# Dense products placed between the state steps of a recurrent scan's last turn

### What is the reference?

```python
for t in range(S):
    y[:, :, t] = einsum('bhd,bhde->bhe', r_t, state)
    Sa = einsum('bhde,bhe->bhd', state, a_t)
    state = state * w_t[:, :, None, :] - einsum('bhd,bhe->bhde', Sa, b_t) + einsum('bhd,bhe->bhde', v_t, k_t)
x = y.transpose(0, 2, 1, 3).reshape(3072, 320)
x = ((x @ w_a) * (x @ w_b)) @ w_out                # d_ff 1536
p = domain_probs / (domain_probs.sum(-1) + 1e-9)
out = sum_e p[:, e] * (maximum(x @ w1[e], 0) @ w2[e])   # 4 experts, d_ff 1024
```

### What was edited?

The x of the first tile is loaded in the scan's last turn, together with the A and B weights of six groups, over scan operands that nobody reads any more. PE runs the first products of groups 0 to 3 between the state steps, and the other engines take their parts of these groups. The check of the decays and the repair move ahead of the last turn, and the repair writes a copy of its own. The order of the weight jobs changes, and so does the number of jobs that each group of the first tile hands on. ScalarE, VectorE and GpSimd wait for the last store of the scan's output (`xout`) after the last turn. Tiles are laid out anew in SBUF.

```diff
+F_EARLY = 4
+W_EARLY = 6
+JOBS_EARLY = 2 * W_EARLY
...
-        jobs1 = [(k, f) for f in range(G1) for k in "abo"]
+        jobs1 = [(k, f) for f in range(W_EARLY) for k in "ab"] + [("o", f) for f in range(F_EARLY)]
+        for f in range(W_EARLY, G1):
+            jobs1 += [("a", f), ("b", f), ("o", f + F_EARLY - W_EARLY)]
+        jobs1 += [("o", f) for f in range(G1 + F_EARLY - W_EARLY, G1)]
...
+        def pe_last_turn(pe):
...
+            pe_step(pe, m, w, 2)
+            pe_early(pe, 0, 0)
+            pe_step(pe, m, w, 3)
+            pe_early(pe, 0, 1)
+            pe_step(pe, m, w, 4)
+            pe_early(pe, 1, 0)
+            pe_u(pe, m, 0)
+            pe_step(pe, m, w, 5)
+            pe_early(pe, 1, 1)
...
+            pe_step(pe, m, w, 9)
+            pe_early(pe, 3, 1)
+            pe_rr(pe, m, 0)
+            pe_step(pe, m, w, 10)
+            pe_u(pe, m, 1)
+            pe_sd(pe, m, 1)
+            pe_ut(pe, m, 1)
+            pe_y(pe, m, w, 0)
+            pe_rr(pe, m, 1)
+            pe_y(pe, m, w, 1)
...
+        def pe_early(pe, f, part):
+            if f == 0 and part == 0:
+                pe.wait_ge(d["xh"], 1)
+                pe.wait_ge(d["wlo"], 2)
+                first_product(0, wA[:, 0], 0, range(5))
+                first_product(1, wB[:, 0], 0, range(5))
+            elif f == 0:
+                pe.wait_ge(d["xl"], 1)
+                first_product(0, wA[:, 0], 0, range(5, 8))
+                first_product(1, wB[:, 0], 0, range(5, 8)).then_inc(d["hf"], 1)
+            elif part == 0:
+                pe.wait_ge(d["wlo"], 2 * f + 2)
...
+                first_product((2 * f) % 4, wA[:, f], 0)
+            else:
+                first_product((2 * f + 1) % 4, wB[:, f], 0).then_inc(d["hf"], 1)
...
         def pe_tile1(pe, t, par, fresh):
...
+            for f in range(F_EARLY if fresh else 0, G1):
                 g = G1 * t + f
                 if fresh:
-                    pe.wait_ge(d["wlo"], 3 * f + 2)
...
+                    pe.wait_ge(d["wlo"], pos1[("b", f)] + 1)
...
+        def second_at_fresh(f):
+            return {4: [0, 1], 5: [2], 6: [3, 4]}[f] if f < 7 else [f - LAG]
...
+        def act_last_turn(act):
...
+            act_step(act, m, w, 2)
+            act_split1(act, 0, 0, True)
+            act_job(act, 2, None)
+            act_job(act, 3, None)
+            act_step(act, m, w, 3)
+            act_a(act, 0, 0, True)
+            act_step(act, m, w, 4)
+            act_ab(act, 0, 0, True)
...
+            act_job(act, 10, None)
+            act_job(act, 11, None)
...
         def jobs_start(job):
             def run(f):
-                for i in range(3 * f + JOBS_FIRST, min(3 * f + JOBS_FIRST + 3, NJ1)):
+                at = JOBS_EARLY + 2 + 3 * (f - F_EARLY)
+                for i in range(at, min(at + 3, NJ1)):
                     job(i, None)
             return run
...
         def pool_tile1(pool, t, par, early, split, jobs):
...
+            for f in range(F_EARLY if early else 0, G1):
+                pool_hl(pool, t, f)
                 jobs(f)
                 if f == 4 and split:
                     pool_split1(pool, t + 1, 1 - par)
...
+            scan_over(pool, False)
...
+            for i in range(JOBS_EARLY, JOBS_EARLY + 2):
                 job(i, None)
+            pool.wait_ge(s["xout"], 32 * PAIRS)
             pool_tile1(pool, 0, 0, True, True, jobs_start(job))
...
+        def sp_ahead(sp):
+            front_over(sp)
+            sp.wait_ge(s["flag"], 1)
+            some = sp.value_load(flag[0:1, 0:1], min_val=0, max_val=1)
+            sp_repair(sp, some)
+            for i in range(2):
+                sp_job(sp, i, None)
+            sp_tile(sp, 0, some)
+            for i in range(2, RAWS):
+                sp_job(sp, i, None)
...
+            for i in range(JOBS_EARLY, NJ1):
+                if i == JOBS_EARLY + RAWS:
+                    scan_over(sp)
                 sp_job(sp, i, None)
...
+                if i == JOBS_EARLY + RAWS:
+                    sp_tile(sp, 1, sp_ahead.some)
```

More of the change, by code:

```diff
@@ L119, in build @@
         win, winv = sb(scan, "win", [ER, CN, CK + 1]), sb(scan, "winv", [ER, CN, CK + 1])
+        ones = sb(scan, "ones", [P, CN * (CK + 1)])
+        reset = sb(scan, "reset", [ER, CN, CK + 1])
+        at, kb = each("at", [P, CN, CK]), each("kb", [P, CN, 2, CK])
+        nt, km = sb(scan, "nt", [P, CN, CK]), sb(scan, "km", [P, CN, CK])
+        tt, zs = sb(scan, "tt", [P, CN, CK]), sb(scan, "zs", [P, CN, CK])
+        wn = [sb(scan, f"wn{i}", [P, WCOLS]) for i in range(2)]
+        wjunk = sb(scan, "wjunk", [P, 2, WCOLS])
+        zmc = sb(scan, "zmc", [P, len(SMALL), NG, CK // 2])
+        mu, m1, zm = sb(scan, "mu", [P, P]), sb(scan, "m1", [P, P]), sb(scan, "zm", [P, len(SMALL), 64])
+        identc, m1c = sb(scan, "identc", [P, CK]), sb(scan, "m1c", [P, CK])
+        yt = sb(scan, "yt", [ER, CN, CK])
+        eyes, eye2 = sb(scan, "eyes", [P, 2 * NG, D]), sb(scan, "eye2", [P, ER])
+        masku = sb(scan, "masku", [P, CK])
         wins = [sb(scan, f"wins{i}", [ER, CN, CK + 1]) for i in range(3)]
-        at, kb = each("at", [P, CN, CK]), each("kb", [P, CN, 2, CK])
         kbt, vu = each("kbt", [P, CN, 2, HB]), each("vu", [P, 2, 2, NG, D])
         xr2 = sb(scan, "xr2", [P, CN, 2 * D])
-        nt, km = sb(scan, "nt", [P, CN, CK]), sb(scan, "km", [P, CN, CK])
-        tt, zs = sb(scan, "tt", [P, CN, CK]), sb(scan, "zs", [P, CN, CK])
         tc = each("tc", [P, CN, CK])
@@ L154, in build @@
         top.enter_context(dense)
-        x2 = sb(dense, "x2", [P, KT, N])
-        xh = [sb(dense, f"xh{i}", [P, KT, TT], F32R) for i in range(2)]
-        xl = [sb(dense, f"xl{i}", [P, KT, TT], F32R) for i in range(2)]
+        xr = sb(dense, "xr", [P, KT, TT])
+        xh = [sb(dense, "xh0", [P, KT, TT], F32R)]
+        xl = [sb(dense, "xl0", [P, KT, TT], F32R)]
+        raw = sb(dense, "raw", [P, RAWS, 3 * P])
         hh = sb(dense, "hh", [P, 4, TT], F32R)
         hl = sb(dense, "hl", [P, 4, TT], F32R)
-        wA = sb(dense, "wA", [P, G1, 5, P], F32R)
-        wB = sb(dense, "wB", [P, G1, 5, P], F32R)
-        raw = sb(dense, "raw", [P, RAWS, 3 * P])
+        asb = sb(dense, "asb", [P, 2, TT])
+        ab = sb(dense, "ab", [P, 2, TT])
+        wab = sb(dense, "wab", [P, G1, 2, 5, P], F32R)
+        wA, wB = wab[:, :, 0], wab[:, :, 1]
+        x2 = sb(dense, "x2", [P, KT, N])
+        xh.append(sb(dense, "xh1", [P, KT, TT], F32R))
+        xl.append(sb(dense, "xl1", [P, KT, TT], F32R))
         pr = sb(dense, "pr", [P, N // P, E])
@@ L176, in build @@
         apool = [psc.enter_context(nc.psum_tensor(f"front{p}", [P, 512], F32)) for p in range(2)]
+        half = [psc.enter_context(nc.psum_tensor(f"level{p}", [P, 512], F32)) for p in range(2)]
         back = psc.enter_context(nc.psum_tensor("back", [P, 2, 512], F32))
-        half = [psc.enter_context(nc.psum_tensor(f"level{p}", [P, 512], F32)) for p in range(2)]
         state = psc.enter_context(nc.psum_tensor("state", [P, 2, 512], F32))
@@ L421, in pe_y @@
             last.then_inc(s["yf"], 1)
+        def pe_last_turn(pe):
+            m, w = PAIRS - 1, (PAIRS - 1) % 2
+            pe_tap(pe, m, w, 0)
+            pe_mct(pe, m, w)
+            pe_step(pe, m, w, 0)
+            pe_step(pe, m, w, 1)
+            pe_tat(pe, m, 0)
+            pe_tat(pe, m, 1)
+            pe_step(pe, m, w, 2)
[7 more added lines that the diff above has]
+            pe_early(pe, 1, 1)
+            pe_step(pe, m, w, 6)
+            pe_early(pe, 2, 0)
+            pe_sd(pe, m, 0)
+            pe_step(pe, m, w, 7)
+            pe_early(pe, 2, 1)
+            pe_ut(pe, m, 0)
+            pe_step(pe, m, w, 8)
+            pe_early(pe, 3, 0)
+            pe_step(pe, m, w, 9)
[8 more added lines that the diff above has]
+            pe_y(pe, m, w, 1)
         def pe_turn_of(pe, n, u, first, last):
@@ L564, in act_sd, with act_check @@
             cp(sd[:, g * SQ:g * SQ + SQ, :], cut(back[:, 1, :], SQ, P)[0:ER, :, 0:ER], ACT.Copy).then_inc(s["sd"], 1)
[L566 to L572, removed]
+        def act_check(act, k):
+            act.wait_ge(s["wn"][k % 2], 16 * (k // 2) + 16)
+            if k:
+                act.wait_ge(s["wc"], k)
+            for i, sign in enumerate((-1.0, 1.0)):
+                j = cp(wjunk[:, i, :], wn[k % 2][:, :], ACT.Relu, bias=limit[:, i:i + 1], scale=sign,
+                       accum_out=lohi[:, 2 * k + i:2 * k + i + 1])
+            j.then_inc(s["wc"], 1)
@@ new lines, in act_last_turn @@
+        def act_last_turn(act):
+            m, w = PAIRS - 1, (PAIRS - 1) % 2
+            act_tap(act, m, w, 0)
+            act.wait_ge(s["save"], PAIRS)
+            act_step(act, m, w, 0)
+            act_mct(act, m)
+            act_job(act, 0, None)
+            act_job(act, 1, None)
+            act_step(act, m, w, 1)
+            act_tat(act, m, 0)
+            act_tat(act, m, 1)
+            act_step(act, m, w, 2)
[6 more added lines that the diff above has]
```

(220 more changed lines are left out.)

56 lines of the change are left out of this document (14 added, 42 removed).

### What did one profiled run look like?

One profiled execution on the slowest core, in us unless ns is written; L12 is line 12 of the kernel. 1 busy time (PEld: TensorE's weight loads), 2 busy tenths in 40 slices (PEclk: granted clock), 3 DMA queues, 4 the chain that ended last, 5 costly groups with the idle time before them and its releaser, 6 DMA issues.

```text
span 1734.3 us, 50566 instructions
## 1 busy us (share of the span) xinstructions
PE 1664.8 (96%) x21736; PEld 1485.8 (86%) x21736; DVE 651.6 (38%) x1256; ACT 575.1 (33%) x1245; POOL 435.8 (25%) x383
## 2 busy tenths in 40 slices
PE   4999999999999869999999989999999999999998
PEld 4888888888888748888888879999999999999997
DVE  6667777677677311111111112222222222222222
ACT  3445445444454334322222322123212321232121
POOL 4211221112211148223323442014201410141010
PEclk8799999899999779999999999999999999999999
DMA  5122322232223143000000100002000200010000
GB/s 143 35 64 83 101 68 71 71 91 83 64 75 92 47 118 99 19 1 19 16 20 0 33 26 9 1 1 58 9 1 0 58 8 0 0 49 15 15 30 31
DMA packets 66736, 74.81 MB, mean 43 GB/s; under 512 B 22661, under 2 KB 56966, under 8 KB 66558
## 3 DMA queue, kind: packets, MB, share of 16 engines
q1 hardware_dynamic: 66558, 72.14, 14.6%
HBM read 64.25 MB, written 7.86 MB: 42 GB/s over the span
## 4 chain that ended last, share of the span: by engine, by line
PE 93%; ACT 2%; DVE 1%; POOL 1%; issue 1%; SPq 1%; DMA 1%; DVEq 0%; POOLq 0%; ACTq 0%
PE hps L1108 35%; PE ops L1118 9%; PE ops L1117 9%; PE ops L1116 9%; PE level L315 4%; PE level L302 4%; PE state L364 3%; PE state L359 2%; PE back L330 2%; PE back L417 2%; PE back L404 2%; PE front L268 1%; PE state L404 1%; PE front L289 1%; PE front L252 1%; PE front L260 1%
## 5 line engine op out<-in xcount | busy, mean ns | idle before, releaser
L1108 PE MATMUL hps<-xh,wA 128*128 128x512 f32 x1320 | 350.0, 395 | 19.0 <-ACT xh L1245 12.1
L1422 DVE SCALAR_TENSOR_TENSOR hl<-hps,hh 128x512 fp32r<-128x512 f32 x192 | 132.8, 692 | 492.5 <-ACT hh L1288 492.5
L1108 PEld LDWEIGHTS hps<-xh,wA 128*128 128x128 f32 x1320 | 239.3, 189 | 56.4 <-issue 12.2
L1288 ACT ACTIVATE hh<-hps 128x512 fp32r<-128x512 f32 x192 | 114.8, 598 | 501.7 <-PE hps L1108 501.7
L1118 PE MATMUL ops<-wB,hl 128*128 128x320 f32 x768 | 237.3, 309 | 0.0
L1117 PE MATMUL ops<-wB,hh 128*128 128x320 f32 x768 | 237.1, 309 | 0.0
L1116 PE MATMUL ops<-wB,hh 128*128 128x320 f32 x768 | 236.5, 308 | 0.0
L1108 PE MATMUL hps<-xl,wA 128*128 128x512 f32 x792 | 223.8, 391 | 0.0
L1501 POOL TENSOR_TENSOR xl<-x,xh 128x1536 fp32r<-128x1536 f32 x23 | 80.8, 3512 | 412.2 <-ACT xh L1250 412.2
L1108 PEld LDWEIGHTS hps<-xl,wA 128*128 128x128 f32 x792 | 149.6, 189 | 33.3 <-DVE xl L1480 0.4
L1399 DVE TENSOR_TENSOR ab<-asb,hps 128x512 f32<-128x512 f32 x72 | 49.6, 688 | 330.3 <-ACT asb L1270 330.3
(11 more groups left out here) (153 smaller groups left out, 2726.2 us busy)
## 6 DMA issues: line engine op xcount, KB each, us to landing
rkb<-in_kb SPq DMA_DIRECT2D x72, 120.0 KB
raw<-in_w SPq DMA_DIRECT2D x32, 192.0 KB, 2.4
raw<-in_w2e SPq DMA_DIRECT2D x32, 160.0 KB, 2.3
vu<-in_vtok SPq DMA_DIRECT2D x64, 60.0 KB, 2.6
wn<-in_wflat SPq DMA_DIRECT2D x16, 240.0 KB, 5.3
rz<-in_rT SPq DMA_DIRECT2D x32, 120.0 KB
ry<-in_rT SPq DMA_DIRECT2D x64, 60.0 KB
uv<-in_vT SPq DMA_DIRECT2D x32, 120.0 KB
```

Source lines behind the costliest of these rows:

```text
L1108: i = nc.tensor.matmul(hps[:, bank, :], w[:, k, :], (xl if low else xh)[par][:, x, :], start=(q == 0), stop=(q == len(PASSES) - 1))
L1288: nc.scalar.activation(hh[:, f % 4, :], hps[:, f % 4, :], ACT.Relu).then_inc(d["hh"], 1)
L1422: nc.vector.scalar_tensor_tensor(out=hl[:, f % 4, :], in0=hps[:, f % 4, :], scalar=0.0, in1=hh[:, f % 4, :].bitcast(F32), op0=ALU.max, op1 ...
```

### What were the times without the change?

| | |
|---|---|
| time, median of 3 | 1733.99 us (1730.76 to 1752.88) |
| profiled execution | 1736.11 us, span 1734.3 us |
| busy: PE, DVE, ACT, POOL | 96%, 38%, 33%, 25% of the span |
| last matmul of the scan starts | 614.63 us |
| first matmul of the dense part | 627.01 us |
| first matmul of group 4 of the dense part (groups count from 0) | 653.38 us |
| 587 to 601 us: PE busy, granted clock | 12.20 of 14 us, 0.50 |
| 601 to 615 us: PE busy, granted clock | 11.85 of 14 us, 0.65 |
| 615 to 627 us: PE busy | 0 of 12 us |
| 627 to 644 us: PE busy, granted clock | 13.52 of 17 us, 0.87 |
| 650 to 700 us: PE busy, granted clock | 49.5 of 50 us, 1.00 |

### Faster or slower?

The kernel now needs 1.3% more time.

The changed kernel is slower: a median of 1753.90 us (1739.67 to 1764.56, 20 runs) against 1736.69 us (1719.76 to 1755.53, 20 runs), ratio 1.0127 with a 95% interval of 1.0095 to 1.016. The ratio leaves out runs over 1.5% above the fastest of their kernel, eight of the kernel before and none of the kernel after, so it is not the ratio of the medians. By it the loss is about 22 us; the medians are 17.2 us apart and the means of all runs (1752.8 and 1739.2 us) 13.6 us. The forecast was 1727 us, with 1713 to 1738.

The account below looks back on a forecast made before the run. TensorE's waits at the seam would go, winning 24 us, but groups 6 to 11 would wait for weights, losing 19 us: about 5 to 6 us faster, 1727 us, 8 in 10 between 1713 and 1738.

Parts of the forecast that it names:

- the ring: First tile, groups 6 to 11: products, copy, multiply, `hh`, `hl`, B weights in sequence; with group 6's queued weights, some 19 us lost.
- what the overlap does in the last turn: Scan's end: seam waits go, first early product about 594 us, last scan matmul about 626 us, some 24 us won.
- a ring of 8.3 us: Groups 6 to 11: 3.65 us products plus 4.7 us to B weights, against 5.4 us TensorE work; 2.9 us lost in each of five.
- 24 less 19: Whole kernel: 24 us won at the scan's end less 19 us lost in the first tile, about 5 to 6 us faster.

### Why was the prediction wrong?

**The main cause of the slower kernel is the ring in the first tile: of the 28.6 us that the stretch with groups 4 to 11 loses, 26.8 are the ring's, more than the overlap wins (21.2 us).** A list of weight jobs that was one group shorter in its lead puts the B weights of group f+1 behind group f's own `hl` on GpSimd, and `hl` needs the products of group f. So products, copy, multiply, `hh`, `hl` and weights run one behind the other. With the weights put one group ahead again and all of the overlap kept, TensorE's waits for them fell from 17.0 to 0.3 us, that stretch from 74.3 to 47.5 us, and the kernel took 1722.38 us beside 1728.31 us of the kernel before (ratio 0.996, 0.9909 to 1.001). Against the ratio of 1.0127 with the ring, that is some 29 us. With the shorter lead put into the kernel before and nothing else, it took 1782.22 us beside 1728.31 us (ratio 1.0275).

**Right: what the overlap does in the last turn.** The prediction put the first early product at 594 us and the last scan matmul at 626 us, 8.8 and 40.8 us behind the start of the last pair's step matrices (585.25 us before); they came 8.8 and 41.9 us behind it. It put group 4 some 24 us earlier, once two second products still to come are counted. From the last pair's step matrices to the point where group 4 is next, the trace has 43.4 us after and 64.6 before: 21.2 us won. (The two kernels that change nothing behind the scan, one with the scan's new places, one with its new checks, have 62.5 and 64.8 us there.) The 12.1 us hole at the end of the scan is 1.06 us. The kernel's time, however, shows less than this win, as told under "Still open".

**Right: the ring, and its waits.** The prediction named the ring and gave it 19 us of TensorE's waiting: 5 us at group 6, behind the load and split of the second x tile, and 2.9 us in each of five groups. Measured: 4.1 us at group 6, with the 3.47 us split of that tile ahead of group 5's `hl` and these weights, then 1.2 and four times 2.9 us, 17.0 us in all. Group 7 waits only 1.2 us because two second products, 3.5 us and not 1.8, run between groups 6 and 7.

**Wrong: the step "a ring of 8.3 us", which kept a group's products at 3.65 us.** The sum counted TensorE's clock only as a gain of the fuller last turn, and not as a loss where the ring makes TensorE wait. From 680 to 700 us TensorE was busy 14.71 of 20 us at a granted clock of 0.79, a mean over both levels, and groups 6 to 11 took 3.9 to 6.8 us each. Groups 4 to 11 together, each from its first matmul to the end of its last, took 41.6 us after and 30.5 us before, 11.1 us more; with the weights one group earlier they took 32.4 us, so 9.2 us of it come with the ring, and the rest is group 4's slow start behind the scan. This term was put at nothing. Of the ring's 26.8 us, 16.7 are waits (17.0 less 0.3) and 9.2 are slower products. In the kernel before with only the lead shortened the clock was 0.86, the products of a group took 5.5 us, and the ring turned in 10.2 us. So the stretch loses 28.6 us, not 19, and 24 less 19 becomes 21.2 less 28.6: slower by 7.4 us.

**Not in the sum: the scan ahead of the last pair.** It is 11.8 us longer in the trace after, which with 7.4 and 0.2 us makes the two spans' difference of 19.3 us up to rounding. The largest piece is the first turn, 48.2 us at a clock of 0.64 instead of 33.7 us at 1.00. A kernel with the new order of the scan's checks and nothing of the overlap shows the same 48.3 us turn, and its time is that of the kernel before by the ratio (0.9999, 0.9973 to 1.0025; the medians are 4.7 us apart); and the kernel with all of the change and the weights earlier has a first turn of 33.6 us. So this piece, 14.5 us, goes with the profiled execution and is not shown to be the change's; how often it comes in either kernel is not known. New places of the scan's tiles alone also left the time as it was (0.9989, 0.9956 to 1.0022).

**Still open.** The traces give the changed part +7.4 us, and -18.3 us when the weights come earlier (92.0 against 110.3 us). The measured times are worse than that in both cases, by 6 to 15 us: 13.6 us by the means of all runs, 17.2 by the medians and 22 by the ratio for the kernel after, and -5.9 by the medians and -7 by the ratio with earlier weights. So a part of the overlap's win, more than half of it in the kernel with earlier weights, does not show in the kernel's time, whether the ring is there or not. The cause is open.

Behind group 11 the traces are alike (1038.7 to 1039.2 us), so what is left lies ahead of the last pair or in the choice of the executions that were profiled: the two kernels with the overlap reach the last pair's step matrices at 589.8 and 597.0 us, the four without at 579.6 to 589.8 us, and the profiled execution of the kernel before, 1736.11 us, is 7.8 us above the median of its runs beside the earlier weights (1728.31 us).

One candidate is TensorE's idle time in the scan, from 62 to 575 us, for nothing that the profile shows: 6.9 us after and 10.9 us with earlier weights, against 5.5 us before, 6.4 with the ring alone, 5.0 with the new places and 7.6 with the new checks; that is 1.4 and 5.4 us, too little for all of it. No run isolates it, and the runs of one kernel are themselves up to 36 us apart (1719.76 to 1755.53 us before).

### What carries over to other kernels?

Where one in-order engine makes both the next operand and the last step of the current group, write down which job stands behind which: one group less of lead made a ring that TensorE could not fill, on an engine that was busy for less than half of the time. When work is moved forward, carry the lead of every prefetch list over to the new starting point, and count it in groups. And cost a new wait on TensorE at more than its length: here 16.7 us of waits came with 9.2 us of slower products, and both went when the lead was put back.

### What did the runs show of the hardware?

The first early products ran slowly although other work surrounded them: 10 matmuls took 4.47 us (605.82 us) at a granted clock of 0.50 (605 to 610 us), right after 3.26 us of idle time, where ten later ones of the same kind take about 2.6 us (1.30 us for 5 at 649.40 us). In the scan, too, slow matmuls can follow a short hole. The kernel after has this row in its last turn but one, a wait that ends on nothing that the profile shows ("issue"):

```profile
576.92 0.27 PE L305 MATMUL level<-tc,nt 64*64 64x64 f32 x1 [1.46 <-issue]
...
579.97 1.56 PE L318 MATMUL level<-zs,tt 64*64 64x64 f32 x48
```

The same 48 matmuls took 0.93 us at 560.42 us. The granted clock from 575 to 587 us is 0.72, and the turn took 35.8 us, against 31.2 us before; that the hole is the cause was not tried. Not every such hole is followed by slow matmuls: one of 1.10 us at 203.3 us was followed by a clock of 1.00. The Trainium skill, TensorE: Matmul & The Clock Gate, Part 1, says that the gate follows how busy TensorE has been of late, and knows two rates, 1.2 and 2.4 GHz; the 0.79 from 680 to 700 us, where TensorE was idle for a quarter of the time, and the slower products there agree. The slow first turn of the kernel after does not: there TensorE was busy by its records all the time, at the lower level.

```profile
60.00:95.00 35.00, 34.99 (x600) 30.11 (x590) 17.40 (x38) 8.07 (x23) 6.44 (x6) 0.51 0.01 2
```

The hole that ends at 576.92 us begins 0.2 us before the end of an instruction load that took 3.28 us (from 572.4 us, in the records of the instruction queue), where most of that queue's loads in the scan take about 1 us. The Trainium skill, Runtime: NRT & Kernel Launch, section Instruction fetch mechanics, says that engines fetch their code in blocks while they run and that the cost is mostly hidden. Here most loads leave no hole: of 116 loads in this trace's scan, eleven have a hole of 0.2 to 1.8 us that begins between 0.2 us before their end and 1.2 us after it, and there is no such hole elsewhere. The six traces have 5.0 to 10.9 us of holes in all from 62 to 575 us. That the late code is their cause was not tried by a run.
